# Turning the second expert's gathered rows on VectorE instead of TensorE, with the ranks and weight units around them moved

## What was changed

- The tiles of expert 1 are gathered by quarters and turned by VectorE; only expert 0's tiles are turned by TensorE. The first-layer weights of expert 1 are loaded by quarters, and the table of row numbers by quarter takes in expert 1.
- The numbers of expert 1's three early tiles get a table of their own (`tab_q_first`), loaded and scaled ahead of the last five chunks of the gated layer. The numbers of the other table are scaled after the fourth column of `up(1, 0)` instead of after `up(0, 1)`.
- `rank_rows` of the last group is issued behind the eighth `up` column instead of behind the seventh; VectorE splits that column before it computes the slots. `gather(5)` is issued ahead of the last group's placing instead of behind it.
- The second-layer weight units of expert 1 are split at: one ahead of `up(1, 1)`, then beside columns 2, 4 and 5, on ScalarE ahead of the column's `relu`. Before, they were beside columns 0, 1, 3 and 5, behind the `relu`.

```diff
-    SQUARES = AHEAD * TILES
+    SQUARES = 1
...
-    LAST_UNITS = [0, 1, 3, 5]
+    LAST_UNITS = [2, 4, 5]
...
+        tab_q_first = sb("tab_q_first", [P, 4, HEAD, 2], I32)
...
         def turned_at(n):
-            return ps_xt.rearrange("p (k m) -> p k m", k=KC) if n < SQUARES else x_t
+            return x_t if squared(n) else ps_xt.rearrange("p (k m) -> p k m", k=KC)
...
+        def squared(n):
+            return ORDER[n] // TILES >= SQUARES
...
         def gathers(n):
-            return 16 * sum(1 if i < SQUARES else 4 for i in range(n % 2, n + 1, 2))
+            return 16 * sum(4 if squared(i) else 1 for i in range(n % 2, n + 1, 2))
...
             def load_expert(e, n):
-                if n < KC and e >= AHEAD:
+                if n < KC and e >= SQUARES:
...
+                    for j in range(4):
+                        sp.dma_start(tab_q_first[j * Q4:(j + 1) * Q4].rearrange("p b n w -> p b (n w)"),
+                                     places.rearrange("(b c e n) w -> c b e (n w)", b=4, c=Q4, e=NE)[:, :, SQUARES, 0:2 * HEAD]
+                                     ).then_inc(tab_q_first_in, 16)
...
-                if n >= SQUARES:
-                    if n == SQUARES:
+                if squared(n):
+                    if n == HEAD:
+                        pool.wait_ge(quarters_first, 1)
+                    if n == AHEAD * HEAD + LATE:
                         pool.wait_ge(quarters_done, 1)
...
                     for b in range(4):
+                        no = tab_q_first[:, b, a, 0:1] if is_early(m) else tab_q[:, b, e - SQUARES, a, 0:1]
                         pool.indirect_dma_start(x_g[:, n % 2, b * P:(b + 1) * P], None, x2_quarters,
-                                                bass.IndirectOffsetOnAxis(tab_q[:, b, e - AHEAD, a, 0:1], 0)
-                                                ).then_inc(gathered[n % 2], 16)
+                                                bass.IndirectOffsetOnAxis(no, 0)).then_inc(gathered[n % 2], 16)
...
+            gather(5)
             place_rows(GROUPS - 1)
-            gather(5)
...
@@ TensorE
-            for f in range(4, 7):
+            for f in range(4, F2C):
                 up(0, 0, f)
             rank_rows(GROUPS - 1)
-            for f in range(7, F2C):
-                up(0, 0, f)
             for a in range(HEAD):
-                turn_g(3 + a)
                 down(0, a)
...
-            turn_g(8)
             down(0, 3)
-            turn_g(9)
             down(0, 4)
...
@@ ScalarE
             xt_high(9)
+            high(1, KC)
             rows_out(0, 4)
             for f in range(F2C):
+                if f in LAST_UNITS:
+                    high(1, KC + 1 + LAST_UNITS.index(f))
                 relu(1, 1, f)
-                if f in LAST_UNITS:
-                    high(1, KC + LAST_UNITS.index(f))
...
@@ VectorE
+                if s == LAST - 5:
+                    dve.wait_ge(tab_q_first_in, 16 * 4)
+                    link(dve.tensor_scalar(quarter[:], quarter[:], 5, None, ALU.arith_shift_right))
+                    to_quarters(tab_q_first[:].rearrange("p b n w -> p (b n) w")[:, :, 0]).then_inc(quarters_first, 1)
...
             hidden_low(0, 0, 2)
+            turn_rows(HEAD)
             hidden_low(0, 0, 3)
...
             hidden_low(0, 0, 6)
+            hidden_low(0, 0, 7)
             slots(GROUPS - 1)
             weights(GROUPS - 1)
-            hidden_low(0, 0, 7)
             for a in range(HEAD):
-                xt_low(3 + a)
+                xt_low(HEAD + a)
+                if a + 1 < HEAD:
+                    turn_rows(HEAD + a + 1)
                 low(1, a)
             low(1, HEAD)
             for f in range(F2C):
                 hidden_low(1, 0, f)
+                if f == 3:
+                    dve.wait_ge(tab_q_in, 16 * 16)
+                    to_quarters(tab_q[:].rearrange("p b e n w -> p (b e n) w")[:, :, 0]).then_inc(quarters_done, 1)
...
             for f in range(F2C):
                 hidden_low(0, 1, f)
+                if f == 1:
+                    turn_rows(8)
...
             xt_low(8)
+            turn_rows(9)
             xt_low(9)
+            low(1, KC)
             for f in range(F2C):
                 hidden_low(1, 1, f)
                 if f in LAST_UNITS:
-                    low(1, KC + LAST_UNITS.index(f))
+                    low(1, KC + 1 + LAST_UNITS.index(f))
```

More of the change, by code:

```diff
@@ L134, in attention_two_moe_program @@
         noise_s = shared[:, 3 * WIN:].rearrange("p (t e) -> p t e", e=NE)
-        tab_q = shared[:, 0:8 * (NE - AHEAD) * TILES].bitcast(I32).rearrange("p (b e n w) -> p b e n w", b=4, n=TILES, w=2)
+        tab_q = shared[:, 0:8 * (NE - SQUARES) * TILES].bitcast(I32).rearrange("p (b e n w) -> p b e n w", b=4, n=TILES, w=2)
         zeros = sb("zeros", [P, P])
@@ L345, in attention_two_moe_program @@
         tab_q_in = sem("tab_q_in")
+        tab_q_first_in = sem("tab_q_first_in")
+        quarters_first = sem("quarters_first")
         quarters_done = sem("quarters_done")
@@ L377, in turned_at @@
         def turned_at(n):
-            return ps_xt.rearrange("p (k m) -> p k m", k=KC) if n < SQUARES else x_t
+            return x_t if squared(n) else ps_xt.rearrange("p (k m) -> p k m", k=KC)
         def turn_no(m):
             return ORDER.index(m)
+        def squared(n):
+            return ORDER[n] // TILES >= SQUARES
         def loads(q):
-            return 16 * sum(4 if i // UNITS >= AHEAD and i % UNITS < KC else 1 for i in range(q % 4, q + 1, 4))
+            return 16 * sum(4 if i // UNITS >= SQUARES and i % UNITS < KC else 1 for i in range(q % 4, q + 1, 4))
         def gathers(n):
-            return 16 * sum(1 if i < SQUARES else 4 for i in range(n % 2, n + 1, 2))
+            return 16 * sum(4 if squared(i) else 1 for i in range(n % 2, n + 1, 2))
         def is_early(m):
@@ L662, in _ @@
             for u in range(2):
-                sp.wait_ge(gathered[u], 16 * ((5 + 1 - u) // 2))
+                sp.wait_ge(gathered[u], gathers(4 - u))
             store_y(GROUPS - 1)
@@ L666, in _ @@
             sp.dma_start(tab[:].rearrange("p n w -> p (n w)"), places.rearrange("(p n) w -> p (n w)", p=P)).then_inc(tab_in, 16)
-            by_quarter = places.rearrange("(b c e n) w -> c b e (n w)", b=4, c=Q4, e=NE)[:, :, AHEAD:NE, 0:2 * TILES]
+            by_quarter = places.rearrange("(b c e n) w -> c b e (n w)", b=4, c=Q4, e=NE)[:, :, SQUARES:NE, 0:2 * TILES]
             for j in range(4):
@@ L1486, in _ @@
                     high(AHEAD, a)
-                xt_high(SQUARES + a)
+                xt_high(AHEAD * TILES + a)
                 rows_out(1, a)
@@ L1712, in low, with to_quarters @@
                 dve.tensor_tensor(unit(e, n, 1), raw[:, n % 4], unit(e, n, 0).bitcast(F32), ALU.subtract).then_inc(e_lo, 1)
+            def to_quarters(numbers):
+                return dve.scalar_tensor_tensor(out=numbers, in0=numbers, scalar=4.0,
+                                                in1=quarter[:].broadcast_to(list(numbers.shape)), op0=ALU.mult, op1=ALU.add)
             def turn_rows(n):
                 dve.wait_ge(gathered[n % 2], gathers(n))
-                if n > SQUARES:
-                    dve.wait_ge(xt_hi, n)
-                    dve.wait_ge(xt_lo, n)
+                dve.wait_ge(xt_hi, n)
+                dve.wait_ge(xt_lo, n)
                 dve.nop(nofuse=True)
@@ L1843, in _ @@
                 if f in LAST_UNITS:
-                    low(1, KC + LAST_UNITS.index(f))
+                    low(1, KC + 1 + LAST_UNITS.index(f))
             for a in range(TILES):
-                turn_rows(SQUARES + a)
+                turn_rows(AHEAD * TILES + a)
                 if a < KC:
                     low(AHEAD, a)
-                xt_low(SQUARES + a)
+                xt_low(AHEAD * TILES + a)
             for e in range(AHEAD, NE):
```

## The computation

```python
x = _moe_ref(x=x, **moe_kwargs)          # (sigmoid(x@w_gate) * (x@w_val)) @ w_out
...
noisy_logits = x @ w_gate + log1p(exp(x @ w_noise)) * noise
top2 = np.argpartition(-noisy_logits, 2, axis=1)[:, :2]
...
for e in range(8):                        # 512 -> 1024 -> 512
    for k in range(2):
        mask = top2[:, k] == e
        h = np.maximum(x[mask] @ w1[e], 0.0)
        out[mask] += top2_w[mask, k, None] * (h @ w2[e])
```

## Baseline

| | before |
|---|---|
| median of 3 runs | 981.28 us (980.07 to 981.43) |
| the profiled execution, its time | 980.59 us |
| its span in the profile | 978.8 us |
| TensorE matmuls | busy 965.6 us (99%) |
| VectorE | busy 514.2 us (53%) |
| ScalarE | busy 372.2 us (38%) |
| GpSimd | busy 407.7 us (42%) |
| chain that ended last | PE 98% |
| longest waits of TensorE | 1.7 us for `chosen` (VectorE), 1.5 us at the start, 0.8 us for `xr` in two waits (VectorE) |

### One profiled run, no edit

How to read it: one execution, slowest core, us unless ns; L and a number is a source line. 1 busy time by engine, 2 the same in 40 slices (tenths; PEclk the granted TensorE clock), 3 DMA queues, 4 the chain that set the end, 5 groups by cost and what they waited for, 6 DMA issues and landing times.

```text
span 978.8 us, 17619 instructions
## 1 busy us (share of the span) xinstructions
PE 965.6 (99%) x6487; PEld 849.7 (87%) x6487; DVE 514.2 (53%) x1279; ACT 372.2 (38%) x892; POOL 407.7 (42%) x402
## 2 busy tenths in 40 slices
PE   8999999999999999999999999999999999999997
PEld 7998888888888888888999798898998989898995
DVE  5665576765757576664555533544433434444430
ACT  6553343433334343423244433443433334343411
POOL 3793224242332434331212514664828384664402
PEclk9999999999999999999999999999999999999999
DMA  6656333343534324232133343672736465472403
GB/s 216 225 180 169 118 112 108 96 138 95 145 104 129 103 72 140 77 98 86 45 119 130 55 128 70 170 169 71 160 82 138 109 150 131 112 167 72 100 3 51
DMA packets 83815, 113.61 MB, mean 116 GB/s; under 512 B 19280, under 2 KB 46928, under 8 KB 83728
## 3 DMA queue, kind: packets, MB, share of 16 engines
q1 hardware_dynamic: 70096, 85.15, 29.3%
q0 software_dynamic: 13344, 27.05, 13.6%
q10 hardware_dynamic: 288, 0.26, 0.1%
HBM read 83.65 MB, written 28.77 MB: 115 GB/s over the span
## 4 chain that ended last, share of the span: by engine, by line
PE 98%; DVE 0%; ACT 0%; issue 0%; POOL 0%; POOLq 0%; ACTq 0%
PE bank L1114 22%; PE bank L1098 22%; PE bank L1003 16%; PE bank L1026 16%; PE bank L1009 10%; PE bank L1007 5%; PE bank L983 2%; PE bank L921 2%; PE bank L1121 1%; PE bank L1052 1%; PE bank L1062 0%; PE bank L1082 0%; PE bank L939 0%; POOL out L801 0%; ACT L1342 0%
## 5 line engine op out<-in xcount | busy, mean ns | idle before, releaser
L1009 PE MATMUL bank<-xr,wr 128*128 128x256 f32 x864 | 242.6, 281 | 0.0
L1003 PE MATMUL bank<-xr,wr 128*128 128x512 f32 x672 | 239.9, 397 | 0.0
L1098 PE MATMUL bank<-wr 128*128 128x256 f32 (+1 forms) x1536 | 223.8, 306 | 0.8 <-DVE xr L1733 0.8
L1098 PEld LDWEIGHTS bank<-wr 128*128 128x128 f32 x1536 | 221.2, 190 | 2.4 <-DVE xr L1733 1.2
L782 POOL DMA_INDIRECT arena<-x_rows,shared x120 | 131.9, 1099 | 137.5 <-DVE v_nat L1720 89.6
L750 POOL TENSOR_TENSOR hr<-arena,hr 128x256 fp32r<-128x256 f32 x84 | 61.8, 736 | 263.6 <-ACT hr L1309 263.6
L1026 PE MATMUL bank<-wr,hr 128*128 128x512 f32 x648 | 170.6, 398 | 0.0
L1009 PEld LDWEIGHTS bank<-xr,wr 128*128 128x128 f32 x864 | 163.6, 189 | 3.5
L1003 PEld LDWEIGHTS bank<-xr,wr 128*128 128x128 f32 x672 | 126.2, 188 | 30.2
L1026 PEld LDWEIGHTS bank<-wr,hr 128*128 128x128 f32 x648 | 114.0, 188 | 23.7 <-issue 0.6
L1114 PE MATMUL bank<-wr 128*128 128x512 f32 (+1 forms) x576 | 133.2, 391 | 0.0
(11 more groups left out here) (159 smaller groups left out, 1006.8 us busy)
## 6 DMA issues: line engine op xcount, KB each, us to landing
arena<-moe_w SPq DMA_DIRECT2D x40, 512.0 KB
arena<-moe_w SPq DMA_DIRECT2D x96, 128.0 KB
p_rows<-arena SPq DMA_DIRECT2D x28, 256.0 KB, 2.0
v_nat<-p_rows SPq DMA_DIRECT2D x112, 64.0 KB
arena<-gv SPq DMA_DIRECT2D x12, 512.0 KB, 4.4
out<-zeros POOLq DMA_DIRECT2D x20, 256.0 KB, 2.8
x_rows<-arena SPq DMA_DIRECT2D x9, 512.0 KB, 4.0
arena<-k SPq DMA_DIRECT2D x17, 256.0 KB, 4.5
```

The source lines that it names most:

```text
L1003: pe.matmul(ps_g[m].rearrange("p (a n) -> p a n", a=2), gv_w[:, f, m, kk], xr[:, g % 2, :, kk], start=(kk == 0), stop=False, skip_group_ch ...
L1009: mm = pe.matmul(ps_g[m][:, 0:GT], gv_w[:, f, 2 + m, kk], xr[:, g % 2, 0, kk], start=False, stop=(kk == KC - 1), skip_group_check=True)
L1098: mm = pe.matmul(ps_h[u % 2][:, 0:n], w1_r[e % 2][:, a, kk, f * P:(f + 1) * P], xT[p][:, b, kk, 0:n], start=(kk + x == 0), stop=(kk == KC ...
```

## Timing with the edit

New time over old: 0.9947, so faster.

| | before | after |
|---|---|---|
| median of 6 runs | 980.36 us (979.24 to 981.43) | 974.73 us (974.40 to 975.88) |
| ratio, 95% interval | | 0.9947 (0.9938 to 0.9957) |
| the profiled execution, its time | 980.59 us | 974.40 us |
| its span | 978.8 us | 972.5 us |
| TensorE matmuls | 965.6 us | 963.2 us |

What follows compares the result with a forecast made beforehand. TensorE, busy 965.6 of 978.8 us, was taken to bound the kernel where the change acts. Turns 1.8, ranks 1.7 and weight units 0.9 sum to 4.4 us off 981.28: 976.9 us, within 975.6 to 979.2.

Steps and rivals of the forecast that it cites:

- off 981.28: Last step: the summed 4.4 us are subtracted from a time before of 981.28 us, giving 976.9 us.
- The turns: Five turns of gathered rows (20 transposes) leave TensorE for VectorE, 0.35 us each in the stream: 1.8 us off.
- The ranks: Last group's ranks behind the eighth column: TensorE arrives about 542.8, marks end 542.35, so no 1.75 us wait: 1.7 us off.
- The weight units: Second half of expert 1: two columns start late, 1.1 us together; units one column apart and one ahead free 0.9 us.
- What was added beside TensorE: 15 more GpSimd transfers of 1.1 us, five VectorE turns of 0.70 us; last weight unit only half a us ahead.
- The danger named: Expert 1's first column or late rows' turn waits for a four-transfer gather: some 6 us back, near 983 us; slower 0.05.

## Review

### Why the prediction was wrong: a sum nearly right, off a base that held a fall of the clock

The forecast was 4.4 us off 981.28, so 976.9 us within 975.6 to 979.2; the time was 974.73 us. The main cause of the measured 5.6 us is what the prediction named: TensorE runs almost without gaps, and the change takes work and waits out of its stream, 4.78 us in the stretch from the end of the gated layer to expert 2 (121.14 to 116.36 us in the profiles). The rest of the 5.6 us is for the most part a fall of TensorE's clock that the kernel before has in some of its executions and the changed one in none of its six.

The step that failed is the last one, "off 981.28", and behind it the price of one wait. TensorE's wait for the chosen experts was priced at its 1.75 us of idle time alone. In part of the executions the granted clock falls to half behind it, which costs another 1.5 us. Executions of the kernel before at a mean granted clock of 0.998 or 0.999 take 979.36 us by the median. Of the 2.2 us by which the forecast missed, 1.9 us are this base, and only 0.2 us are the sum of the terms (4.4 us forecast, 979.36 less 974.73, 4.63 us, measured). With the base at 979.36 the forecast would have been 975.0 us; with 4.78 us off the old base it would have been 976.5 us, inside the range. That the sum came so close was in part luck, since its terms were off in both directions.

- **The turns, forecast 1.8 us.** The mechanism held, the size did not: 2.3 us. It was read as the time from a turn's first transpose to the next matmul, 0.35 us, times five. Thirty more turns, put into the changed kernel with their output unused, cost 0.475 us each ahead of `down` tiles and 0.433 us each between columns, since the first matmul behind a turn also loses about 0.1 us. The changed kernel without its turns on VectorE took 977.18 us, 2.45 us more, 2.32 us of them in the stretch.
- **The ranks, forecast 1.7 us with no wait behind the eighth column.** TensorE did not wait for the chosen experts any more, but the eighth column itself now waited 0.34 us for VectorE's split of the sixth, which stood behind the first choice of experts, a small chain of dependent steps. The forecast had looked at when the marks end and not at what the same VectorE chain does to the columns ahead of it. The term came to 1.4 us of idle time. With the sixth column split ahead of that choice the wait went and the kernel took 974.20 us.
- **The ranks need the earlier gather.** The prediction did not list the moved gather as something that the gain hangs on, and it does. With the ranks moved alone in the kernel before, TensorE waited 2.43 us for a gather that was issued behind the placing of rows, and the kernel took 981.89 us; with the gather ahead of the placing it took 978.17 us.
- **The weight units, forecast 0.9 us.** 1.08 us in the stretch: the eight late columns went from 12.76 to 11.68 us. Of this 0.5 us is uncertain, since with the units at their old places they took 12.27 to 12.29 us in the profiles of four other kernels; 12.76 us stands in one profile only. Against those the term is 0.6 us and the whole stretch 4.3 us.
- **The sum.** The ranks with the earlier gather took 1.86 us off the stretch, 0.48 us of it in the late columns of expert 1, which leaves 1.38 us. 2.32 + 1.38 + 1.08 = 4.78 us, and the change without its turns on VectorE gave 2.46 us of stretch, so the parts add up. Against the forecast the turns were 0.5 us too small and the ranks 0.3 us too large.
- **The base.** The 981.28 us were the median of three executions. Of 66 later ones, 37 ran at a mean granted clock of 0.998 or 0.999, most of them at 979.0 to 979.9 us, and 29 at 0.997 or less and 980.6 us or more. In two profiles of kernels with the same wait the difference is seen: after 1.76 us of waiting for the chosen experts the clock fell to half for 3.4 us, which cost 1.5 us. With the wait filled by transposes one of 11 executions was at 0.997 or less, beside 14 of 24 of the kernel before. The change removes the wait, and all six of its executions were at 0.998 or 0.999. That the first three executions held such a fall is inferred, since their clocks are not on record: 981.28 and 981.43 us are longer than each of the 37, the longest of which took 980.84 us, and within the range of the 29. In the same way the saving of 5.6 us by the medians of six is 4.6 us from kernel to kernel and some 1 us of falls of the clock in the kernel before. The profile that the prediction read had the wait and no fall behind it, so its rows could not show the price; the spread of 1.4 us in the three times was a hint that the range should have been wider below.
- **What was added beside TensorE** stayed off its path, as forecast: VectorE's last split of expert 1's first weights ended at 557.9 us, the first column started at 558.67, 0.8 us later (the forecast said half a us). The danger named, that a gather of four transfers reaches TensorE and the time ends near 983 us, did not come in the change, but it is real: with the third gather put back behind the placing the kernel took 982.74 us, with the later numbers computed late 981.02 us, each with a wait of over 4 us and a fall of the clock behind it.

Left open: why executions of all kernels spread by some 1 us ahead of the stretch. In some profiles TensorE waited 0.7 to 1.7 us at the first scores, 7 to 8 us from the start, in some not at all, and in three it waited another 1.0 to 1.1 us at the first group's weight splits. Those three turn expert 1's rows on TensorE, and all three had the queries in time; four profiles with the turns on VectorE and the queries in time show no such wait. So part of it may belong to the change, but no run separated layout from chance there.

### What to carry to other kernels

Where TensorE's stream has no gaps, count what an instruction in it costs by inserting thirty of them and dividing, not by its row: the matmuls behind it pay too. When a wait is moved, follow the engine that ended it, and see what its chain does to the work on either side and which transfers are queued behind; one reordered line can hold the gain of another. And where the times of one kernel fall in two groups, compare their granted clocks before taking a median of three as the base.

### What the runs showed of the hardware

- A TensorE wait of 1.75 us was followed by the lower clock level in part of the executions. Kernels with that wait had 43 of 100 executions at a mean granted clock of 0.997 or less, kernels with no wait above 0.4 us in the same stretch 3 of 43, one of them among the 11 with the wait filled by transposes. Two of the four profiles with the wait show the fall, two do not.
- Where it was seen, the clock was 0.50 (1.2 of 2.4 GHz) for some 3.4 us, at 1.4 to 1.6 us of cost. Waits of 2.4, 4.4 and 4.7 us were followed by a fall in the three profiles that had them, but half of the executions of the kernel with the 2.4 us wait were at 0.998 or 0.999. Waits of up to 1.1 us, and two of 1.4 and 1.7 us at 8 us from the start, were followed by none.
- A turn of a 128x512 tile by four transposes costs a dense matmul stream 0.43 to 0.48 us, of which only 0.35 us stand in its own rows; some 0.09 us more stand in the first matmul behind it. The same turn on VectorE took 0.70 us, beside TensorE, and its rows came by four transfers in place of one: 15 transfers more for five tiles, and GpSimd's busy time rose from 407.7 to 424.5 us.
